# Chunked decayed attention ahead of two feed-forward stages: scores from undecayed rows, decays in the mask table, other places for the decays and releases

### What does this kernel compute?

```python
def _attn_ref(q, k, v):                      # batch 4, heads 8, seq 768, head_dim 64
    gamma = 1.0 - 2.0 ** (-5.0 - np.arange(H, dtype=np.float32))
    scale = 1.0 / np.sqrt(D)
    for t in range(S):
        state = gamma[None, :, None, None] * state + np.einsum('bhd,bhe->bhde', k[:, :, t], v[:, :, t])
        y[:, :, t] = scale * np.einsum('bhd,bhde->bhe', q[:, :, t], state)
    return y

def _moe_ref(x, w_a, w_b, w_out):            # 3072 tokens, 512 wide, 1536 inner
    return (x @ w_a) * (x @ w_b) @ w_out

def _moe2_ref(x, w_gate, w_output_gate, w1, w2):   # 8 experts of 1024, one expert per token
    e_idx = np.argmax(x @ w_gate, axis=1)
...
    for e in range(E):
        mask = e_idx == e
        ye = np.maximum(x[mask] @ w1[e], 0.0) @ w2[e]
        out[mask] = gate_w[mask, None] * eom[mask, e, None] * ye
```

### What does the change do?

- Scores are computed from q and k as fetched. The mask table holds scale times gamma^(t-s) for each head, 0 where s is after t (a table of 128x1024 in place of 128x128), and VectorE multiplies the scores by it.
- GpSimd writes the decayed q, for the cross term, to a buffer of its own of four steps. It multiplies k by gamma^(127-s) in place, where before it multiplied v.
- The state's decay is four ScalarE instructions to a step, into `state_dec`, and VectorE adds to it.
- q and k are fetched in one transfer. A round's q and k are released together, once kv and the decayed q are done; v is released after within. The first weights of the feed-forward are fetched ahead of the last two v.
- The low parts of the first two x groups are computed on GpSimd. The first weight splits stand earlier on ScalarE and VectorE, as do two memsets on VectorE.
- TensorE's and GpSimd's loops over batches are unrolled.

```diff
@@ -69,12 +69,15 @@
     c[:, C_ID1:C_ID1 + TILES] = r[:, None] + P * np.arange(TILES)[None, :] + 1
-    c[:, C_VDEC:C_VDEC + H] = gamma[None, :] ** -(r + 1.0)[:, None]
-    c[:, C_MASK:C_MASK + P] = r[:, None] <= r[None, :]
+    c[:, C_KDEC:C_KDEC + H] = gamma[None, :] ** (P - 1 - r)[:, None]
     for p in range(PAIRS):
...
         c[:, C_QDEC + p * P:C_QDEC + (p + 1) * P] = scale * g[:, None] ** (r + 1)[None, :]
+    lag = r[None, :] - r[:, None]
+    for h in range(H):
+        at = C_MASK + (h % 2 * PAIRS + h // 2) * P
+        c[:, at:at + P] = np.where(lag >= 0, scale * gamma[h] ** np.maximum(lag, 0), 0.0)
     return c.astype(np.float32)
...
@@ -164,11 +167,12 @@
     small_at = at[0]
-    dec_t = place("dec_t", (P, H + PAIRS + P))
-    vdec, sdec, mask = dec_t[:, 0:H], dec_t[:, H:H + PAIRS], dec_t[:, H + PAIRS:]
+    kdec_t = place("kdec_t", (P, H + PAIRS))
     qdec_t = place("qdec_t", (P, PAIRS * P))
+    mask_t = place("mask_t", (P, 2, PAIRS, P))
+    q_dec = place("q_dec", (P, 2 * ROUND, PAIRS * P))
     states = place("states", (P, CH - 1, PAIRS, D))
-    state_sum = place("state_sum", (P, PAIRS, D))
+    state_dec = place("state_dec", (P, PAIRS, D))
     probs = (place("probs0", (P, ROUND, H, P)),
...
@@ -275,6 +280,10 @@
     x_groups = xT_dram.rearrange("a p t -> (a p t)").rearrange("(g p c) -> g p c", g=GROUPS, p=P)
+    def q_decs_until(r):
+        return r // RB * (CH - 1) + ROUND * (r % RB + 1) - 1
...
@@ -307,25 +316,31 @@
-    def split_w_lo(dve, f):
+    def split_wab_lo(dve, f):
         cols = slice((f % 2) * P, (f % 2 + 1) * P)
...
                                 wab_hi[:, f // 2, :, cols].bitcast(F32), ALU.subtract).then_inc(w_lo_done, 1)
+    def split_wo_lo(dve, f):
         dve.wait_ge(w_hi_done, 2 * f + 2)
...
         return a.rearrange("p (i t) -> p i t", i=TG)
+    def split_w_lo(dve, f):
+        split_wab_lo(dve, f)
+        split_wo_lo(dve, f)
...
-    def split_ready_lo(dve, g):
+    def split_ready_lo(pool, g):
         for k in range(KD):
-            dve.wait_ge(x_hi_done, KD * g + k + 1)
-            nc.vector.tensor_tensor(by_step(x_lo[g][:, k]), x_all[:, x_at(g * TG):x_at(g * TG) + TG, k],
+            pool.wait_ge(x_hi_done, KD * g + k + 1)
+            nc.gpsimd.tensor_tensor(by_step(x_lo[g][:, k]), x_all[:, x_at(g * TG):x_at(g * TG) + TG, k],
                                     by_step(x_hi[g][:, k].bitcast(F32)), ALU.subtract).then_inc(x_lo_done, 1)
...
@@ -333,46 +348,36 @@
-        def load_q(r, i):
+        def load_qk(r, i):
             c, frm = step(r, i)
-            sp.dma_start(rows[:, c, 0], frm[:, 0]).then_inc(q_in[c], 16)
-        def load_k(r, i):
+            kinds = slice(0, 3 if c < CH - 1 else 2)
+            sp.dma_start(rows[:, c, kinds], frm[:, kinds]).then_inc(qk_in[c], 16)
+        def load_v(r, i):
             c, frm = step(r, i)
-            kinds = slice(1, 3) if c < CH - 1 else slice(1, 2)
-            sp.dma_start(rows[:, c, kinds], frm[:, kinds]).then_inc(k_in[c], 16)
-        def load_v(r):
-            for i in range(ROUND):
-                c, frm = step(r, i)
-                sp.dma_start(rows[:, c, 3], frm[:, 3]).then_inc(v_in[c], 16)
+            sp.dma_start(rows[:, c, 3], frm[:, 3]).then_inc(v_in[c], 16)
...
             for i in range(ROUND):
-                load_q(r, i)
-                load_k(r, i)
-            load_v(r)
+                load_qk(r, i)
+                load_v(r, i)
         sp.dma_start(ident, const_in[:, C_IDENT:C_IDENT + P]).then_inc(table_in, 16)
...
             sp.wait_ge(kv_done, r + 1)
-            load_k(r + RB, 0)
-            load_k(r + RB, 1)
+            sp.wait_ge(q_dec_done, q_decs_until(r))
+            for i in range(ROUND):
+                load_qk(r + RB, i)
             if r > 0:
-                sp.wait_ge(cross_done, r)
-                load_q(r - 1 + RB, 0)
-                load_q(r - 1 + RB, 1)
                 sp.wait_ge(attn_done, r + CREDIT)
-                load_v(r - 1 + RB)
-        last = ROUNDS - RB
-        sp.wait_ge(cross_done, last)
-        load_q(ROUNDS - 1, 0)
-        load_q(ROUNDS - 1, 1)
-        sp.wait_ge(attn_done, last + CREDIT)
-        load_v(ROUNDS - 1)
+                for i in range(ROUND):
+                    load_v(r - 1 + RB, i)
         load_wab(sp, 0)
         load_wo(sp, 0)
+        sp.wait_ge(attn_done, ROUNDS - RB + CREDIT)
+        for i in range(ROUND):
+            load_v(ROUNDS - 1, i)
         sp.wait_ge(attn_read, (READY + 2) * TG // ROUND + CREDIT)
...
@@ -405,29 +410,31 @@
     def pool_attention(pool):
+        kdec = kdec_t[:, 0:H].unsqueeze(2).to_broadcast([P, H, D])
         def decays(b, j):
-            first = isinstance(b, int) and b == 0 and j == 0
+            r = b * RB + j
+            for i in kv_steps(j):
+                c = ROUND * j + i
+                k = rows[:, c, 2].rearrange("p (h d) -> p h d", h=H)
+                pool.wait_ge(qk_in[c], (b + 1) * 16)
+                nc.gpsimd.tensor_tensor(k, k, kdec, ALU.mult).then_inc(k_dec_done, 1)
             for i in range(ROUND):
                 c = ROUND * j + i
-                q = rows[:, c, 0]
-                pool.wait_ge(q_in[c], (b + 1) * 16)
-                if first and i == 0:
-                    pool.wait_ge(qdec_in, 16)
-                nc.gpsimd.tensor_tensor(q, q, qdec_t, ALU.mult).then_inc(q_dec_done, 1)
-            for i in range(ROUND):
-                c = ROUND * j + i
-                v = rows[:, c, 3].rearrange("p (h d) -> p h d", h=H)
-                pool.wait_ge(v_in[c], (b + 1) * 16)
-                if first and i == 0:
-                    pool.wait_ge(dec_in, 16)
-                nc.gpsimd.tensor_tensor(v, v, vdec.unsqueeze(2).to_broadcast([P, H, D]), ALU.mult).then_inc(v_dec_done, 1)
-        decays(0, 0)
-        with pool.Fori(0, B - 1) as b:
+                if c == 0:
+                    continue
+                pool.wait_ge(qk_in[c], (b + 1) * 16)
+                if r > 1:
+                    pool.wait_ge(cross_done, r - 1)
+                nc.gpsimd.tensor_tensor(q_dec[:, (ROUND * r + i) % (2 * ROUND)], rows[:, c, 0], qdec_t, ALU.mult).then_inc(q_dec_done, 1)
+        pool.wait_ge(kdec_in, 16)
+        pool.wait_ge(qdec_in, 16)
+        for b in range(B):
             for j in range(RB):
-                decays(*following(b, j))
-        for j in range(RB - 1):
-            decays(*following(B - 1, j))
+                decays(b, j)
+                if b == 2 and j < READY:
+                    split_ready_lo(pool, j)
...
@@ -438,52 +445,70 @@
-        act.dma_start(qdec_t, const_in[:, C_QDEC:N_CONST]).then_inc(qdec_in, 16)
-        act.dma_start(dec_t, const_in[:, C_VDEC:C_QDEC]).then_inc(dec_in, 16)
+        def decayed_states(b, j):
+            for i in kv_steps(j):
+                c = ROUND * j + i
+                if c == 0:
+                    continue
+                act.wait_ge(state_new, b * (CH - 1) + c)
+                for p in range(PAIRS):
+                    ins = nc.scalar.activation(state_dec[:, p], states[:, c - 1, p], ACT.Copy, scale=kdec_t[:, H + p:H + p + 1])
+                ins.then_inc(state_dec_done, 1)
+        for o in range(2):
+            act.dma_start(mask_t[:, o].rearrange("p a t -> p (a t)"),
+                          const_in[:, C_MASK + o * PAIRS * P:C_MASK + (o + 1) * PAIRS * P]).then_inc(mask_in[o], 16)
+        act.dma_start(kdec_t, const_in[:, C_KDEC:C_QDEC]).then_inc(kdec_in, 16)
+        act.dma_start(qdec_t, const_in[:, C_QDEC:C_MASK]).then_inc(qdec_in, 16)
+        act.wait_ge(kdec_in, 16)
+        decayed_states(0, 0)
         for b in range(B):
             for j in range(RB):
-                if (b, j) == (B - 1, RB - 1):
-                    split_wab_hi(act, 0)
+                r = b * RB + j
+                if r + 1 < ROUNDS:
+                    decayed_states((r + 1) // RB, (r + 1) % RB)
                 evict(b, j)
...
                     split_ready_hi(act, j)
-        split_wo_hi(act, 0)
-        split_w_hi(act, 1)
+                if r == ROUNDS - 3:
+                    split_wab_hi(act, 0)
+                if r == ROUNDS - 2:
+                    split_wo_hi(act, 0)
+                    split_wab_hi(act, 1)
+        split_wo_hi(act, 1)
...
         def probabilities(b, j):
-            buf = probs[j]
             for i in range(ROUND):
...
                 dve.wait_ge(scores_done, n + 1)
-                if i == 0:
-                    dve.wait_ge(dec_in, 16)
                 for o in range(2):
-                    ins = nc.vector.tensor_tensor(buf[:, i, o::2, :], bank[2 * i + o].rearrange("p (a t) -> p a t", a=PAIRS),
-                                                  mask.unsqueeze(1).to_broadcast([P, PAIRS, P]), ALU.mult)
+                    if n == 0:
+                        dve.wait_ge(mask_in[o], 16)
+                    ins = nc.vector.tensor_tensor(probs[j][:, i, o::2, :], bank[2 * i + o].rearrange("p (a t) -> p a t", a=PAIRS),
```

(63 more changed lines are left out.)

### What does the profiler show before the change?

How to read it: one execution, slowest core, us unless ns; L and a number is a source line. 1 busy time by engine, 2 the same in 40 slices (tenths; PEclk the granted TensorE clock), 3 DMA queues, 4 the chain that set the end, 5 groups by cost and what they waited for, 6 DMA issues and landing times.

```text
span 1088.7 us, 18281 instructions
## 1 busy us (share of the span) xinstructions
PE 1053.3 (97%) x6499; PEld 941.7 (87%) x6500; DVE 429.1 (39%) x818; ACT 276.9 (25%) x486; POOL 127.1 (12%) x113
## 2 busy tenths in 40 slices
PE   6897999999999999999999999997999999999997
PEld 5887999999999999999999999985788888888886
DVE  4684442232222223223223222348455544464552
ACT  1213332212212212122112121122334333243431
POOL 5770000000000000000000000014111211112111
PEclk9998999999999999999999999998999999999999
DMA  9989801001001001001000000041653533335311
GB/s 350 313 266 292 215 1 59 1 1 59 1 1 59 1 1 58 1 1 59 1 29 30 1 29 1 1 143 61 213 189 116 187 136 116 113 116 197 122 34 35
DMA packets 37254, 98.15 MB, mean 90 GB/s; under 512 B 4621, under 2 KB 11149, under 8 KB 37200
## 3 DMA queue, kind: packets, MB, share of 16 engines
q1 hardware_dynamic: 32432, 83.17, 23.0%
q0 software_dynamic: 4480, 13.90, 3.7%
q10 hardware_dynamic: 288, 0.33, 0.1%
HBM read 80.08 MB, written 18.09 MB: 90 GB/s over the span
## 4 chain that ended last, share of the span: by engine, by line
PE 91%; DMA 3%; DVE 3%; POOL 1%; issue 1%; SPq 1%; ACT 0%; POOLq 0%; DVEq 0%
PE bank L922 37%; PE bank L940 18%; PE bank L1306 14%; PE bank L1282 13%; DMA rows<-in_steps 3%; PE bank L1290 2%; PE bank L551 1%; PE bank L609 1%; PE bank L505 1%; PE bank L723 1%; PE bank L517 1%; POOL rows L423 1%; PE bank L537 1%; POOL rows L416 1%; PE bank L732 1%
## 5 line engine op out<-in xcount | busy, mean ns | idle before, releaser
L922 PE MATMUL bank<-x_hi,wab_hi 128*128 128x384 f32 x768 | 259.7, 338 | 4.7 <-issue 4.7
L922 PE MATMUL bank<-x_hi,wab_lo 128*128 128x384 f32 x768 | 259.1, 337 | 0.0
L922 PE MATMUL bank<-x_lo,wab_hi 128*128 128x384 f32 x768 | 258.5, 337 | 0.0
L868 DVE TENSOR_TENSOR g_sb<-bank,b_sb 128x384 f32<-128x384 f32 x96 | 53.5, 558 | 380.4 <-PE bank L922 380.4
L922 PEld LDWEIGHTS bank<-x_hi,wab_hi 128*128 128x128 f32 x768 | 145.4, 189 | 8.6 <-issue 4.9
L922 PEld LDWEIGHTS bank<-x_lo,wab_hi 128*128 128x128 f32 x768 | 145.3, 189 | 3.7
L922 PEld LDWEIGHTS bank<-x_hi,wab_lo 128*128 128x128 f32 x768 | 145.1, 189 | 0.0
L940 PE MATMUL bank<-wo_hi,g_hi 128*128 128x512 f32 x288 | 116.3, 404 | 0.0
L940 PE MATMUL bank<-wo_hi,g_lo 128*128 128x512 f32 x288 | 114.0, 396 | 0.0
L684 ACT COPY b_sb<-bank 128x384 f32<-128x384 f32 x96 | 46.3, 482 | 265.6 <-PE bank L922 265.6
L940 PE MATMUL bank<-wo_lo,g_hi 128*128 128x512 f32 x288 | 113.7, 395 | 0.0
(11 more groups left out here) (161 smaller groups left out, 1204.3 us busy)
## 6 DMA issues: line engine op xcount, KB each, us to landing
raw<-in_w SPq DMA_DIRECT2D x64, 512.0 KB, 6.4
rows<-in_steps SPq DMA_DIRECT2D x52, 256.0 KB, 7.0
rows<-in_steps SPq DMA_DIRECT2D x20, 512.0 KB, 6.3
wab_raw<-in_weights SPq DMA_DIRECT2D x24, 256.0 KB, 7.6
x_dram<-y_sb SPq DMA_DIRECT2D x8, 768.0 KB, 4.0
xT_dram<-x_all SPq DMA_DIRECT2D x6, 768.0 KB, 12.3
x_raw<-xT_dram SPq DMA_DIRECT2D x6, 768.0 KB, 5.3
wo_raw<-in_weights SPq DMA_DIRECT2D x4, 768.0 KB, 9.6
```

The source lines that it names most:

```text
L868: nc.vector.tensor_tensor(g_sb[:, f % 2], bank[2 * (f % 2)][:, 0:GT], b_sb[:, f % 2], ALU.mult).then_inc(g_done, 1)
L922: ins = nc.tensor.matmul(bank[to][:, 0:GT], wab(w, f, j), x[s][:, k, :], start=(k == 0 and m == 0), stop=(k == KD - 1 and m == 2))
```

### What were the times without the change?

| | |
|---|---|
| median of 3 runs | 1091.67 us (1089.18 to 1093.13) |
| profiled execution | 1090.56 us, its span 1088.7 us |
| PE busy (matmul) | 1053.3 us, 97% |
| PEld busy (weight load) | 941.7 us, 87% |
| VectorE busy | 429.1 us, 39% |
| ScalarE busy | 276.9 us, 25% |
| GpSimd busy | 127.1 us, 12% |
| HBM read, written | 80.08 MB, 18.09 MB |

### Did it help?

Faster: a run takes 0.84% less time than it did.

The changed kernel takes 1082.09 us (median of 4 runs, 1081.63 to 1083.53) against 1091.85 us before (median of 4), a ratio of 0.9916 with a 95% interval of 0.9895 to 0.9937. The profiled execution took 1083.53 us, with a span of 1081.2 us. That is 9.8 us less by the medians and 7.5 us less between the two spans.

What follows compares the result with a forecast made beforehand. Attention was taken as held back mostly by GpSimd, with a feed-forward behind it that shifts rigidly. Terms -5 -2 +1.2 -4.7 -2 +1.5 = -11.0 us gave 1080.7 us, range 1074 to 1088.

Steps and rivals of the forecast that it cites:

- the entrance of the feed-forward: Between attention and the feed-forward's first products: 4.7 us of idle time and 2 us of lowered clock were to go.
- 4.3 us in attention: In attention: 5 us from scores and 2 from earlier releases, less 1.2 for the mask table and 1.5 for GpSimd's added work.
- 4.7 for the wait: Feed-forward entrance: with the memset ahead of DVE's weight splits, the 4.66 us before TensorE's first product go.
- 2 for the clock: First 48 feed-forward products: 3.0 us of their 11.40 are a lowered clock after idling, of which 2 come back.
- waiting for GpSimd: Attention's scores: 11.7 us held back by GpSimd's products with q; starting from rows as they land wins 5.
- earlier releases: Attention's transfers: q and v released earlier, so those at 323 GB/s come nearer 395, winning 2 us.
- the larger mask table: Attention's transfers: the mask table adds 0.46 MB, costing 1.2 us at 395 GB/s.
- the x splits moved to GpSimd: GpSimd in attention: eight x splits from DVE, at most 10.5 us, mostly where GpSimd is ahead; 1.5 us charged.
- the 395 GB/s that were hoped for: Attention's transfers: the early rate, which later ones at 323 GB/s could come nearer through earlier releases, for 2 us.
- not waiting for a table: Start of attention: the first scores wait for no table, part of the 5 us taken for scores.

### Why was the prediction right?

The forecast was 1080.7 us and the measured time is 1082.09, within the range and 1.4 us above it. The larger part of its sum, the entrance of the feed-forward (6.7 of 11.0 us), was right in mechanism and nearly in size (7.5). The rest, 4.3 us in attention, was forecast as a gain that lasts; 1.2 us were left at attention's end in the two profiles and 1.6 in two whose clock stayed full, because of a wait that the prediction had not seen. That the total came within 1.4 us all the same is in part luck: the entrance gave 0.8 us more than was taken, and the medians differ by 9.8 us where the two profiled spans differ by 7.5.

**Main cause: a memset that stood behind weight splits on VectorE.** TensorE's first feed-forward product waited for it, 4.66 us, and the 48 products after that idle time took 11.40 us where 8.52 are normal: the granted clock was 0.50, the level of 1.2 GHz, from 95.6 to 101.5 us. With the two memsets moved ahead of attention and nothing else changed but bounds on three register loads, which cost nothing that shows, the kernel before fell from 1090.89 to 1084.39 us: 6.5 of the 9.2 us that the whole change gave in the same set. The prediction took 4.7 for the wait, which was exact, and 2 for the clock, which measured 2.9. Put back in the changed kernel, the memsets cost 3.3 us: its weight splits start earlier, so the wait was 2.58 us, and the clock did not fall behind it in the profile (the intervals of the two times overlap a little).

**Attention: waiting for GpSimd taken as 5 us, earlier releases as 2, the larger mask table as -1.2, the x splits moved to GpSimd as -1.5.** The sum is 4.3 us. At the scores of the twelfth and last round the changed kernel is 4.9 us ahead (76.22 against 81.11 us), which looks like the sum, but 1.5 us of it are a lowered clock behind a wait of 3.23 us in the fourth round of the kernel before; with the clock full in both, the lead is 3.8 us. Nor are the single terms shown:

- The scores had stood 11.7 us for GpSimd, but 6.7 of them were the start, which stays (6.3 us, now for the landing itself), so 5 us was all of this wait that could go. From the first scores to those of the twelfth round TensorE stood still for 7.7 us before (busy 66.7 of 74.4) and 5.6 us after (64.3 of 69.9): part of what went came back as waits for landings and for the first state.
- With the scores behind GpSimd's products again, the fifth to the twelfth round took 45.5 us instead of 40.7; in the kernel before they took 44.2. So the scores' independence carries most of the lead, and it is also what makes the x splits harmless: they take 7.8 us of GpSimd's time, and from 40 us to attention's end no wait of TensorE's is put down to GpSimd, so the 1.5 us charged for them were too much.
- With q fetched anew only behind cross, as before, the last round's scores began 0.5 us later, which is within what profiles of nearly the same code differ by. Nor did the transfers come near the 395 GB/s that were hoped for: from 46 to 59 us they ran at 336, after 323. The 2 us for earlier releases are not confirmed.

**What was missing: the last v.** The prediction let the gain of attention pass to the end. The changed kernel fetches 1.75 MB of weights ahead of the last two v, and beside them go two stores of 768 KB; v then lands 10.29 us after its issue, and TensorE waits 2.12 us. In one profile its clock fell behind that wait (cross 1.92 us for 1.03), in another of the same code it did not. With v ahead of the weights that wait was gone, but it was no cure by itself (1082.41 us against 1081.73 for the changed kernel beside it): the weights then landed late, and ScalarE stood at their split with the eviction behind it. With weights, split and stores all later, attention ended at 86.4 us and the kernel took 1079.08 us, against 1091.91 us of the kernel before beside it. With half of each v row left out from the fourth round on, the changed kernel's attention ended 2.1 us earlier at full clock. The kernel before gained 0.5 us by it as measured, and an estimated 1.4 us once the lowered clock of both its profiles is taken off; so it is not shown that the amount moved is a limit only after the change.

**Early rounds.** The forecast that the first scores would gain from not waiting for a table held for scores (6.30 against 6.67 us) but not for kv: k's table now comes behind 512 KB of mask, and kv of the first round is 1.4 us later. It costs nothing in the end: with that table first and ScalarE's table load out of the way, kv came 1.4 us earlier and kv of the fourth round at the same 31.2 us, where a landing sets the time (transfers ran at 404 GB/s from 6 to 34 us in the changed kernel). The Trainium skill, in "DMA: Bandwidth & Descriptors", section "Issuing engines are not separate DMA queues", says that transfers issued by different engines run on the same 16 DMA engines and interleave. The trace agrees: tables issued by ScalarE at 0.72 to 2.1 us landed beside SyncE's rows, the last one 9.24 us after its issue.

What stays open: how much of the attention part, 1.2 us between the two profiles and 2.7 by the medians (9.2 less the 6.5 of the memsets, each uncertain by some 2 us), is each piece's, since undoing one (q released behind cross again, 1086.64 us) also moved the late fetch of weights and v. The unrolled loops of TensorE and GpSimd and the state's decay on ScalarE were never undone alone. Between 104 us and the end the single profiles differ by 1 to 5 us for reasons that no run here separates.

### What carries over to other kernels?

Look first at the boundary between two stages: an instruction that takes 0.1 us and needs nothing, standing behind work of the next stage in an engine's order, cost 6.5 us here. Only a later matmul of the gating reads what it clears, yet TensorE waited for it at the head of the feed-forward; moving that wait would be the other cure, which no run tried. When an early fetch is put into a stretch where the queues are full, name what it delays and who stands behind it on each engine; the fetch, the work that waits for it and the stores beside it have to move together. And read a gain at several points of the stage: the lead of 4.9 us in the twelfth round and the 1.2 us at its end told where to look. Before two profiles are subtracted, compare the granted clock stretch by stretch: here each had lost some 1.5 us to a lowered clock, in different rounds.

### What did the runs show of the hardware?

- A pause of TensorE of 2.1 to 3.3 us lowered its clock in some executions and not in others. At the feed-forward's entrance, after 2.58 us idle, 48 products took 8.58 us, at full clock; after 4.66 us they took 11.40 us, and 10.72 us in another profile with the same wait (granted clock 0.50 at first in both, the level of 1.2 GHz). In attention a wait of 2.12 us for the last v was followed by cross at 1.92 us in one profile and at 1.03 us in another of the same code. In the fourth round a wait of 3.23 us was followed by scores of 3.14 us, one of 3.34 us in the same code by scores of 2.20 us. The Trainium skill, in "TensorE: Matmul & The Clock Gate", section "Part 1: The HAM clock gate (the "warmup" mystery)", says that the point at which the clock rises varies from run to run, since the hardware's observation does not restart with the kernel. The traces agree, 11.40 and 10.72 us behind the same wait, and the two pairs in attention show that whether it falls at all varies too. A price for a short idle time must carry the clock as a chance.
- ScalarE's table load takes 1.28 us. In the kernel before it ran at 1.66 us, in idle time; in the changed kernel the first instruction that needs it waits for the first state, and the load stands behind that wait, on the chain:

```profile
15.36 1.28 ACT L455
...
16.65 1.07 ACT state_dec L455 x4
```

  The Trainium skill, in "ScalarE: Activation LUTs", section "What ACT_TABLE_LOAD costs", gives about 1283 ns for it; the trace agrees. A small activation ahead of the wait takes it off, though it gained nothing here.
- Four ScalarE instructions over 128x64 for one state take 1.07 us, two of VectorE over 128x256 took 0.83 before at their shortest (1.2 in the median). The detour costs time, but TensorE waited for a state only once that the profile shows, for 1.1 us.
